# A decayed linear attention with two MLP blocks on one Trainium2 core: the first attention chunk in two halves, fewer warm-up products, and another order of the vector work at the seam to the first MLP

## The diff under test

Chunk 0's gates are loaded in two halves of two head pairs, and exponential, gate and the two functions of the seed run on each half; scan waits for each half by itself. The warm-up has 18 products of the identity instead of 32, and chunk 0's scores have no fillers ahead of them. In the first stage VectorE does `lo_of_x` ahead of `update_state`, and in the last round `mask(5)` stands ahead of `scan(6)` and `grow_k(6)`. `decay_q(6)`, which stood in the first stage, now stands in the first phase (n = 6) behind the mixed parts, with `mask(6)` behind the last of them, and `scan(7)` and `grow_k(7)` behind the first and second hidden tile. TensorE's `scores_of(6)` moves from ahead of the mixed products to behind the third hidden tile. ScalarE's parts of chunks 6, 7 and 8 move to suit.

```diff
--- before.py
+++ after.py
@@ -26,7 +26,7 @@
 FT = FH // P
 RING = 3
 EPS = 1e-6
-WARM_UP = 32
+WARM_UP = 18
 FILL_SCORES = 6
 FILL_OUTPUT = 6
 FILL_MIXED = 5
@@ -93,6 +93,7 @@
 
         f_in, k_in, qv_in = [[sem(f"{n}_in{i}") for i in range(RING)] for n in ("f", "k", "qv")]
         consts_zero, const_ready = sem("consts_zero"), sem("const_ready")
+        first_in = [sem("first_in0"), sem("first_in1")]
         exp_done, gate_done, scan_done = sem("exp_done"), sem("gate_done"), sem("scan_done")
         log_done, seed_done = sem("log_done"), sem("seed_done")
         product_done, decay_done = sem("product_done"), sem("decay_done")
@@ -159,6 +160,9 @@
         def uses(n):
             return n // RING + 1
 
+        def halves_first(n):
+            return n + 2
+
         def states_after(n):
             return n // NC * (NC - 1) + min(n % NC + 1, NC - 1)
 
@@ -234,7 +238,9 @@
             def load_w2(i):
                 sp.dma_start(w2_piece(w2_raw, i), w2_v[:, 3 * i:3 * i + 3, :]).then_inc(w2_in[i], 16)
 
-            load_f(0)
+            for i in range(2):
+                half = slice(2 * i, 2 * i + 2)
+                sp.dma_start(fkq[:, 0, 0, half, :], fkq_in[0, 0, :, 0, half, :]).then_inc(first_in[i], 16)
             load_f(1)
             load_k(0)
             load_qv(0)
@@ -308,19 +314,19 @@
         def _(act):
             def exp(n):
                 f = fkq[:, n % RING, 0, :, :]
-                act.wait_ge(f_in[n % RING], 16 * uses(n))
+                act.wait_ge(f_in[n % RING], 16 * (uses(n) - (n % RING == 0)))
                 nc.scalar.activation(f, f, ACT.Exp, scale=-1.0).then_inc(exp_done, 1)
 
             def gate(n):
                 g = fkq[:, n % RING, 0, :, :]
-                act.wait_ge(exp_done, n + 1)
+                act.wait_ge(exp_done, halves_first(n))
                 nc.scalar.activation(g, g, ACT.Identity, bias=1.0).then_inc(gate_done, 1)
 
             def seed(n):
                 d = fkq[:, n % RING, 0, :, :]
                 act.wait_ge(scan_done, HP * (n + 1))
                 nc.scalar.activation(d, growth[:, :, :], ACT.Ln).then_inc(log_done, 1)
-                act.wait_ge(log_done, n + 1)
+                act.wait_ge(log_done, halves_first(n))
                 nc.scalar.activation(d, d, ACT.Exp, scale=-1.0).then_inc(seed_done, 1)
 
             def rows_of_kd(n):
@@ -374,13 +380,28 @@
                 out, func = (mix[:, :], ACT.Copy) if kind == "mix" else (hid[0][:, i, :], ACT.Relu)
                 split_hi(nc, out, bank(b, item)[:, 0:NT], func).then_inc(hi_done, 1)
 
+            def first_half(i):
+                f = fkq[:, 0, 0, 2 * i:2 * i + 2, :]
+                act.wait_ge(first_in[i], 16)
+                nc.scalar.activation(f, f, ACT.Exp, scale=-1.0).then_inc(exp_done, 1)
+                act.wait_ge(exp_done, i + 1)
+                nc.scalar.activation(f, f, ACT.Identity, bias=1.0).then_inc(gate_done, 1)
+
+            def first_seed(i):
+                d = fkq[:, 0, 0, 2 * i:2 * i + 2, :]
+                act.wait_ge(scan_done, 2 * i + 2)
+                nc.scalar.activation(d, growth[:, 2 * i:2 * i + 2, :], ACT.Ln).then_inc(log_done, 1)
+                act.wait_ge(log_done, i + 1)
+                nc.scalar.activation(d, d, ACT.Exp, scale=-1.0).then_inc(seed_done, 1)
+
             def alone():
-                exp(0)
-                gate(0)
+                for i in range(2):
+                    first_half(i)
+                for i in range(2):
+                    first_seed(i)
                 exp(1)
                 gate(1)
-                seed(0)
-                for n in range(NC):
+                for n in range(NC - 1):
                     if n:
                         keep_xT(n - 1)
                     rows_of_kd(n)
@@ -395,6 +416,9 @@
                         hi_of_V()
                     if n == 4:
                         hi_of_w1(0)
+                keep_xT(NC - 2)
+                rows_of_kd(NC - 1)
+                hi_of_x(NC - 2)
                 keep_xT(NC - 1)
 
             def weights_between(c, i):
@@ -423,12 +447,15 @@
                         hi_of_w1(1)
                     evacuate(b, MIX)
                     if attending:
-                        seed(n + 1)
+                        seed(n if n == NC else n + 1)
                     for i, item in enumerate(UTS):
                         evacuate(b, item)
                         if attending and i == CT - 1:
                             rows_of_kd(n)
-                if attending and n + 2 < CHUNKS:
+                if n == NC:
+                    exp(n + 1)
+                    gate(n + 1)
+                elif attending and n + 2 < CHUNKS:
                     exp(n + 2)
                 if c == 0:
                     if b:
@@ -439,8 +466,10 @@
                         weights_between(c, i)
                     if a == B:
                         prefetching(c, i)
-                    if attending and c and i == 1 and n + 1 < CHUNKS:
+                    if attending and (c or n == NC) and i == 1 and n + 1 < CHUNKS:
                         seed(n + 1)
+                if n == NC:
+                    exp(n + 2)
                 if attending:
                     keep_xT(n)
                     if c < NC - 1:
@@ -505,11 +534,14 @@
                 nc.vector.tensor_tensor(x, bank(b, item)[:, 0:NT], x, ALU.add).then_inc(uT_added, 1)
 
             def scan(n):
-                dve.wait_ge(gate_done, n + 1)
                 if n == 0:
                     dve.wait_ge(const_ready, 3)
+                else:
+                    dve.wait_ge(gate_done, halves_first(n))
                 unless_first(dve, decay_done, n)
                 for hp in range(HP):
+                    if n == 0 and hp % 2 == 0:
+                        dve.wait_ge(gate_done, hp // 2 + 1)
                     nc.vector.tensor_tensor_scan(growth[:, hp, :], fkq[:, n % RING, 0, hp, :], cap[:, :], 1.0,
                                                  ALU.mult, ALU.min).then_inc(scan_done, 1)
 
@@ -521,7 +553,7 @@
 
             def decay_q(n):
                 d, q = fkq[:, n % RING, 0, :, :], fkq[:, n % RING, 2, :, :]
-                dve.wait_ge(seed_done, n + 1)
+                dve.wait_ge(seed_done, halves_first(n))
                 dve.wait_ge(kd_done, n + 1)
                 nc.vector.tensor_tensor(growth[:, :, :], growth[:, :, :], d, ALU.mult).then_inc(product_done, 1)
                 dve.wait_ge(product_done, n + 1)
@@ -582,14 +614,18 @@
                 scan(0)
                 grow_k(0)
                 decay_q(0)
-                for n in range(NC):
+                for n in range(NC - 1):
                     scan(n + 1)
                     grow_k(n + 1)
                     mask(n)
                     decay_q(n + 1)
-                    update_state(n)
                     if n:
                         lo_of_x(n - 1)
+                    update_state(n)
+                mask(NC - 1)
+                scan(NC)
+                grow_k(NC)
+                lo_of_x(NC - 2)
                 lo_of_piece(0)
 
             PIECES = {(0, 1): 2, (0, 4): 3, (0, 6): 4, (1, 1): 5, (1, 2): 6, (1, 3): 7}
@@ -611,22 +647,27 @@
                 before, behind = share(c)
                 if c == 0 or attending:
                     lo_of_x(n - 1)
-                if goes_on:
+                if goes_on and n > NC:
                     scan(n + 1)
                 if c == 0:
                     evacuate(b, MIX)
-                    if goes_on:
+                    if goes_on and n > NC:
                         grow_k(n + 1)
                     mixed_parts(b)
-                    if attending:
+                    if n == NC:
+                        decay_q(n)
+                        lo_of_piece(1)
+                    elif attending:
                         mask(n)
-                    if a == 1:
-                        lo_of_piece(1)
                     for item in UTS[3:6]:
                         evacuate(b, item)
+                    if n == NC:
+                        mask(n)
                 for i, item in enumerate(before):
                     evacuate(b, item)
-                    if c and goes_on and i == 0:
+                    if n == NC and i == 0:
+                        scan(n + 1)
+                    if n == NC and i == 1 or c and goes_on and i == 0:
                         grow_k(n + 1)
                     if c and attending and i == 1:
                         mask(n)
@@ -803,7 +844,8 @@
                 keep_busy(ps_m[:, 3, 0:P], WARM_UP)
                 turn_kd(0)
                 for n in range(NC):
-                    fill_scores(n)
+                    if n:
+                        fill_scores(n)
                     scores_of(n)
                     if n:
                         turn_x(n - 1)
@@ -820,12 +862,12 @@
                     turn_x(n - 1)
                 if c == 0:
                     mix_x(b)
-                if attending:
```

(11 more changed lines are left out.)

## The computation

```python
# q, k, v, f_logit: 4 batches x 8 heads x 768 tokens x 48
f = 1.0 / (1.0 + np.exp(-f_logit))
for t in range(S):
    state = f[:, :, t, :, None] * state + np.einsum('bhd,bhe->bhde', k[:, :, t], v[:, :, t])
    y[:, :, t] = np.einsum('bhd,bhde->bhe', q[:, :, t], state)
x = y as (batch, 768, 384)
# first MLP, weights 768x32, 32x768, 384x1536, 1536x384
h = x.transpose(0, 2, 1) @ U @ V
u = x + h.transpose(0, 2, 1)
x = u + np.maximum(u @ w_ch1, 0.0) @ w_ch2
# second, gated MLP: w_in 384x1024, gelu, layer norm, w_sg 768x768 over tokens, w_out 512x384
```

## Baseline

| | |
|---|---|
| median of 3 executions | 708.89 us |
| the profiled execution's own time | 708.4 us |
| its span in the profile | 705.1 us |
| TensorE busy | 694.2 us (98%) |
| VectorE busy | 407.9 us (58%) |
| ScalarE busy | 238.3 us (34%) |
| GpSimd busy | 80.5 us (11%) |
| mean rate of the DMA queues | 69 GB/s |
| granted TensorE clock, mean | 0.998 |

### Its profile

How to read it: one execution, slowest core, us unless ns; L and a number is a source line. 1 busy time by engine, 2 the same in 40 slices (tenths; PEclk the granted TensorE clock), 3 DMA queues, 4 the chain that set the end, 5 groups by cost and what they waited for, 6 DMA issues and landing times. The chain is left out here.

```text
span 705.1 us, 13161 instructions
## 1 busy us (share of the span) xinstructions
PE 694.2 (98%) x5537; PEld 665.1 (94%) x5537; DVE 407.9 (58%) x731; ACT 238.3 (34%) x432; POOL 80.5 (11%) x95
## 2 busy tenths in 40 slices
PE   8999999999999999999999999899999999999997
PEld 8989999999999999999999999799989999998996
DVE  5999956548556548556525232286563555656244
ACT  4567623415424315423203222173033205213210
POOL 1020000000000000000000312134032003203000
PEclk9999999999999999999999999999999999999999
DMA  7894121212111212110002300440030030000001
GB/s 211 258 303 106 57 70 55 88 56 88 56 56 59 84 55 90 55 43 31 5 1 79 112 1 34 149 153 1 28 107 1 1 127 9 1 34 34 1 0 68
DMA packets 28299, 48.83 MB, mean 69 GB/s; under 512 B 3024, under 2 KB 14288, under 8 KB 28240
## 3 DMA queue, kind: packets, MB, share of 16 engines
q1 hardware_dynamic: 25040, 43.27, 19.8%
q10 hardware_dynamic: 3200, 4.72, 1.9%
HBM read 38.54 MB, written 9.44 MB: 68 GB/s over the span
## 5 line engine op out<-in xcount | busy, mean ns | idle before, releaser
L47 PE MATMUL ps_m<-hid_h,w_h 128*128 128x384 f32 x288 | 98.4, 342 | 0.0
L47 PE MATMUL ps_m<-uT_h,w_h 128*128 128x384 f32 x288 | 97.9, 340 | 0.0
L49 PE MATMUL ps_m<-hid_h,w_l 128*128 128x384 f32 x288 | 96.4, 335 | 0.0
L49 PE MATMUL ps_m<-uT_h,w_l 128*128 128x384 f32 x288 | 96.4, 335 | 0.0
L48 PE MATMUL ps_m<-uT_l,w_h 128*128 128x384 f32 x288 | 96.3, 334 | 0.0
L48 PE MATMUL ps_m<-hid_l,w_h 128*128 128x384 f32 x288 | 96.2, 334 | 0.0
L489 DVE SCALAR_TENSOR_TENSOR hid_l<-ps_m,hid_h 128x384 fp32r<-128x384 f32 x96 | 52.8, 556 | 58.0 <-ACT hid_h L41 58.0
L41 ACT ACTIVATE hid_h<-ps_m 128x384 fp32r<-128x384 f32 x96 | 46.7, 490 | 102.9 <-PE ps_m L49 102.8
L47 PE MATMUL psum<-w_sgT_h,vn_h 128*128 128x384 f32 x192 | 64.1, 334 | 0.0
L48 PE MATMUL psum<-w_sgT_l,vn_h 128*128 128x384 f32 x192 | 64.1, 334 | 0.0
L49 PE MATMUL psum<-w_sgT_h,vn_l 128*128 128x384 f32 x192 | 64.1, 334 | 0.0
(11 more groups left out here) (151 smaller groups left out, 1434.1 us busy)
## 6 DMA issues: line engine op xcount, KB each, us to landing
fkq<-fkq_dram SPq DMA_DIRECT2D x72, 224.0 KB, 2.9
v<-v_rows_dram SPq DMA_DIRECT2D x24, 256.0 KB, 3.5
w_raw<-moe_w_ch_dram SPq DMA_DIRECT2D x8, 576.0 KB, 6.4
x_dram<-stage ACTq DMA_DIRECT2D x8, 576.0 KB, 3.0
out_dram<-o_sb SPq DMA_DIRECT2D x24, 192.0 KB, 1.9
x_a<-x_dram SPq DMA_DIRECT2D x2, 1152.0 KB, 5.8
w_sgT_raw<-moe_w_sgT_dram SPq DMA_DIRECT2D x6, 384.0 KB, 5.5
x_b<-x_dram SPq DMA_DIRECT2D x2, 1152.0 KB, 8.2
```

What stands on the lines that cost most here:

```text
L47: nc.tensor.matmul(out, lh, rh, start=start, stop=False)
L49: return nc.tensor.matmul(out, ll, rh, start=False, stop=stop)
```

## Timing with the edit

The kernel needs nearly the same time, 0.42% less.

The kernel takes 705.95 us, the median of 13 executions (705.41 to 708.11), against 708.79 us (708.12 to 711.58) before in the same comparison. The ratio is 0.9958 with a 95% interval of 0.9945 to 0.997: about 2.8 us faster.

What follows compares the result with a forecast made beforehand. VectorE was taken to set the pace in the first stage and TensorE from the second phase on. 5.0 us gained before the mixing less 2.5 us paid back left 2.5 us: 706.4 us, 704.2 to 708.5 with 8 chances in 10.

Steps and rivals of the forecast that it cites:

- The start: First stage: scores wait for the decayed q, not the warm-up; first mask at about 10.8 us instead of 14.30, 3.5 us gained.
- The later rounds and the mixing 5.0 us earlier: First stage: low half of x fills VectorE's 0.34 us waits, about 1.5 us more; mixing starts some 5.0 us earlier.
- The payback of 2.5 us in the first phase: First phase: moved-in scores (1.16 us of TensorE), decay of q and waits make the next phase begin 2.5 us later against the mixing.
- From there on TensorE is the limit in both kernels, and the difference stays: From the second phase on: TensorE limits both kernels, so 5.0 - 2.5 = 2.5 us remains gained.
- The way to the other side: Second phase: VectorE falls further behind, weight pieces come late for output tiles, TensorE loses 6 us instead of 2.5; about 710 us.

## Review

### Why the prediction was right, and where it was not

The time forecast was 706.4 us, and 705.95 was measured; the direction and the size hold. The sum behind it was 5.0 us gained ahead of the mixing less 2.5 us paid in the first phase. The measured parts are 4.49 less 2.84, which leaves 1.65 us of earlier work, and about as much came from a place that the forecast did not have. By its own terms, at their measured size, it would have said 707.2 us; that it came within 0.5 us is luck.

**The main cause.** Two things make the 2.8 us. The first is the start. With halves, 18 warm-up products and no fillers alone, the first mask came at 10.76 us instead of 14.30 and the second phase 3.70 us earlier, which TensorE carried unchanged to its gap of 2.2 us near 450 us, ahead of the gated MLP. The order of the state added 0.7 us. The other moves at the seam (decay of q, mask and scores of chunk 6 and the scan of chunk 7, all moved into or back in the first phase) took 2.8 us back: from the mixing to the second phase it took 18.78 to 18.80 us in every profile of a kernel with them, and 15.94 us in every profile without. What is left is 1.5 us by the end of the last vector work (699.77 against 701.27 us, in two profiles in which TensorE's clock did not fall behind that gap; where it falls, that costs 1.6 us).

The second thing is the time that is not work: 5.53 us instead of 7.13 between the last vector instruction and the end, 1.6 us shorter. All of it lies outside the profile's span (1.72 us instead of 3.30). It goes with a second program that never runs: with that program left out, the whole part is 4.2 us in each of three kernels. 1.5 + 1.6 = 3.1 us is the difference of two such profiles (708.40 and 705.30 us). The second term may be larger, since the kernel before had 3.26 to 4.13 us outside its span in 22 executions of two later comparisons, and the changed kernel 1.65 to 1.80 us in all of its 17. And with the second program left out of both, the change was ahead by only 0.36 us in the medians (706.61 and 706.25 us); there its second phase came 0.95 us earlier in the profiled executions, as the load of q and v had landed later. So the earlier work is worth something between 0.4 and 1.65 us, and the rest of the 2.8 us is time outside the work.

**The start: right.** The forecast said that the scores would wait for the decayed q instead of the warm-up, and that the first mask would start at about 10.8 us. It started at 10.67, and the scores waited 0.27 us for q. The fourteen products fewer took 3.19 us less and not 4, which cost nothing for that reason. What limits the start now is a load: the last pass of the decay waits for q and v together (0.32 us), though it reads only q. How much of it is the halves and how much the shorter warm-up was not measured apart.

**The later rounds and the mixing 5.0 us earlier: the waits right, the limit missed.** 4.49 us came: 3.63 from the first mask, 0.86 from the rounds behind it, where the forecast had 1.5. It took VectorE for the limit of the first stage throughout. With the low half of x ahead of the state a round took 6.97 us instead of 7.14, and then TensorE was full, with its fillers (products of the identity that compute nothing). It was busy for 13.94 of the 13.94 us of two rounds, where it had been busy for 14.07 of 14.29. The 0.16 us that are left of the wait of 0.34 us are the same limit seen from VectorE. The two rounds in the windows view of the kernel after (TensorE's is the first busy time):

```profile
30.36:44.30 13.94, 13.94 (x241) 12.71 (x239) 11.67 (x20) 8.82 (x16) 3.44 (x4) 1.00 1.03 289
```

So the mask of the last chunk, put ahead of the next scan and 4.88 us earlier than before, bought nothing. From the first mask to the mixing it took 41.62 us with the whole change, and 41.61 us with the same start and order but the seam as before. The last round in the timelines of the kernel after (TensorE and VectorE):

```profile
43.20 1.16 PE L788 MATMUL ps_m<-fkq 48*128 48x128 f32 x16
44.41 1.23 DVE L572 TENSOR_TENSOR scores<-ps_m,causal 128x1024 f32<-128x1024 f32 x1 [1.83 <-PE ps_m L788]
44.68 1.50 PE L768 MATMUL ps_m<-ident 128*128 128x128 f32 x12
46.11 0.43 PE L815 MATMUL ps_m<-fkq,state 112*32 112x128 f32 x8
...
48.47 0.55 PE L699 MATMUL ps_m<-ident,xT 128*128 128x128 f32 x3 [0.61 <-ACT xT L343]
...
49.85 0.55 DVE L591 TENSOR_TENSOR x_l<-ps_m,x_h 128x384 fp32r<-128x384 f32 x1
50.78 0.34 PE L710 MATMUL ps_m<-x_l,U 128*128 128x384 f32 x1
```

and in the kernel before:

```profile
48.99 1.50 PE L727 MATMUL ps_m<-ident 128*128 128x128 f32 x12
49.29 1.22 DVE L540 TENSOR_TENSOR scores<-ps_m,causal 128x1024 f32<-128x1024 f32 x1
50.61 0.42 PE L774 MATMUL ps_m<-fkq,state 112*32 112x128 f32 x8
```

The mask waited 1.83 us for the scores and was done at 45.64 us, but the output (46.11) stood behind six fillers that ran until 46.18; before, mask and fillers ended together (50.51 and 50.49). From the transpose of the last x (48.47) to the mixing (52.29) it is 3.82 us in both orders of the seam, and 3.83 before. The low half of that x was ready (50.40) ahead of its product (50.78), so the first weight piece, which took 1.9 us instead of 1.35 ahead of it, did not hold the mixing up. What fewer fillers in the last rounds would give was not run.

**The payback of 2.5 us in the first phase: right in each part, 0.3 us short.** The scores were put at 1.16 us of TensorE and took 1.16, the output waited 0.41 us for the mask, and the transpose 1.17 us for the product with k: 2.74 of the 2.84 us that the phase became longer, counted from the mixing. The moves at the seam are a net loss: with the order of the state on the old start they made the kernel slower by 0.5% (0.34 to 0.67%), and without the second program the kernel with start and order but the old seam took 702.89 us and the whole change 706.25.

**"From there on TensorE is the limit in both kernels, and the difference stays": this step failed.** It holds up to the last work, where the clock behind the gap near 450 us is the same: 1.65 us at the second phase and 1.62 at the gap in the first profile of the changed kernel, 1.49 at the second phase and 1.50 at the end of the last vector instruction in the second, which had no drop. But the time does not end there. 7.13 us of the kernel before lie between its last vector instruction and its time, 3.3 us of them outside the span, and this part changes with the program even where no work of it changes. A kernel with the earlier start and the new order of the state, but with the seam as before, ended its work 2.56 us before the whole change and was not faster in time beyond the spread (705.93 against 706.33 us in one comparison), because 8.87 us followed instead of 5.53.

**The way to the other side** was that weight pieces would come late in the second phase and TensorE lose 6 us. It lost 2.8 us, and from the second phase to the gap nothing.

### What to carry to other kernels

Where an engine idles for work of its neighbour in the first microseconds, look first at what that neighbour was given to keep it busy: fillers there stood in front of the very work that was waited for. The same fillers in every later round became the limit as soon as the other engine lost 0.17 us a round, and took what a further reordering should have gained. Work that runs in a wait of TensorE is free, and moved into a phase where TensorE has no gap it is paid in full, with the waits of what depends on it on top; price a move where it goes, not where it leaves. And when a change is worth a few tenths of a per cent, compare marks inside the program beside the times, up to the end of the last work: the clock can add or hide 1.6 us, the end of the program more.

### What the runs showed of the hardware

The end of a program is not a constant. Between the last vector instruction and the end of the time, with what of the time lies outside the span, lay 7.13, 5.53, 8.99, 8.87 and 8.53 us in kernels that end with the same store and the same jump over a second program, and 4.2 us in three that have no such jump. The five differ in the number and order of the instructions ahead of it (13,161 in all in the kernel before, 13,107 with the change, 13,086 in the two of nearly 9 us, 13,182 in the last). The part outside the span alone was 3.26 to 4.13 us in 22 executions of the kernel before and 1.65 to 1.99 us in every execution of all the others. The Trainium skill says in "Runtime: NRT & Kernel Launch", section "Instruction fetch mechanics", that instructions are fetched ahead in sequence in blocks of 16 KiB, and that "a taken branch whose target isn't in the current 2-page window forces a DMA fetch of the target page before execution can continue". The traces agree in part: behind the last work there were four instruction packets where the end took 8.53 to 8.99 us, three where it took 5.53, and one where there was no second program. But there were three as well where it took 7.13, so the packets do not tell the kernel before from the changed one. Which engine's jump it is, and which position makes it short, was not tried.

TensorE's clock fell behind a gap of 2.2 us in five of nine profiled executions, and in one of two of the changed kernel: products of 512 columns started every 0.43 us instead of 0.23 for about 3 us, at a granted clock of 0.58 over 4 us (its two levels are 1.2 and 2.4 GHz), and the rest of the kernel came 1.6 us later. In both profiles of the changed kernel TensorE had been busy for all of the 7.00 us from 440 us on, at a granted clock of 1.00.

A low part of a weight piece on VectorE took 1.90 us with the change, where it took 1.34 to 1.35 in its other places; a GpSimd instruction (47.72 to 48.71 us) ran beside it for the first 0.7 us. Likewise the copy of the decay ends on GpSimd took 3.38 us instead of 0.71 where VectorE worked beside it (58.62 us). That they slow one another was not tested.
